# VectorE waits for GpSimd's row gathers, and the first routing phases move into both arms of a branch

**Profiler page.** The page is one execution under the profiler, slowest core; times in us unless marked ns, Lnnn a source line. Parts: engine busy times, 40 slices in busy tenths (PEclk is TensorE's granted clock), DMA queues, the critical chain, the costliest instruction groups (busy, mean ns, idle before and its releaser), DMA issues.

```text
span 891.0 us, 16210 instructions
## 1 busy us (share of the span) xinstructions
PE 778.6 (87%) x6032; PEld 729.8 (82%) x6033; DVE 427.9 (48%) x1058; ACT 278.0 (31%) x548; POOL 180.0 (20%) x130
## 2 busy tenths in 40 slices
PE   5999999347797979798999889999999999999991
PEld 3899898337797979787899879898989898989990
DVE  4244544783928365463402655454454545454411
ACT  3345654001121212111124313434343433343310
POOL 2000000040405050513110011222222222222212
PEclk9999999657988979797989989999999999999996
DMA  9930000050515234151856325455445454431212
GB/s 220 262 132 14 37 25 25 16 189 19 207 50 195 104 123 172 55 190 37 304 222 199 97 63 157 106 156 120 155 118 156 105 156 110 152 82 38 37 38 35
DMA packets 49272, 104.20 MB, mean 117 GB/s; under 512 B 19952, under 2 KB 22000, under 8 KB 49216
## 3 DMA queue, kind: packets, MB, share of 16 engines
q1 hardware_dynamic: 40096, 79.98, 27.4%
q0 software_dynamic: 9120, 23.45, 11.1%
HBM read 87.64 MB, written 16.30 MB: 117 GB/s over the span
## 4 chain that ended last, share of the span: by engine, by line
PE 72%; DVE 10%; POOL 6%; issue 4%; DMA 4%; DVEq 2%; ACT 1%; POOLq 0%; SPq 0%; ACTq 0%
PE PS L705 12%; PE PS L798 11%; PE PS L800 10%; PE PS L799 10%; POOL XE L420 5%; PE PS L535 5%; PE PS L717 5%; PE PS L498 4%; PE PS L515 3%; DVE arena L1268 3%; DMA XE<-routed_rows,TOKI 3%; DVE LISTED L1247 2%; PE PS L846 2%; PE PS L653 2%; PE PS L879 1%
## 5 line engine op out<-in xcount | busy, mean ns | idle before, releaser
L420 POOL DMA_INDIRECT XE<-routed_rows,TOKI x16 | 61.0, 3812 | 319.1 <-DVE TOKI L1256 316.3
L705 PE MATMUL PS<-XTm,W 128*128 128x192 f32 x512 | 108.8, 366 | 1.0 <-ACT XTm L961 0.7
L798 PE MATMUL PS<-XH,WS_A 128*128 128x416 f32 x256 | 93.2, 364 | 11.8 <-DVE HL L1363 8.7
L705 PEld LDWEIGHTS PS<-XTm,W 128*128 128x128 f32 x512 | 94.0, 213 | 1.6 <-issue 0.9
L798 PE MATMUL PS<-HH,WS_A 128*128 128x416 f32 x256 | 91.4, 357 | 0.0
L717 PE MATMUL PS<-HTm,W 128*128 128x192 f32 x512 | 89.7, 330 | 1.4 <-issue 1.4
L800 PE MATMUL PS<-XH,WS_A 128*128 128x416 f32 x256 | 90.9, 355 | 0.0
L799 PE MATMUL PS<-XL,WS_A 128*128 128x416 f32 x256 | 90.5, 354 | 0.0
L800 PE MATMUL PS<-HH,WS_B 128*128 128x416 f32 x256 | 90.3, 353 | 0.0
L799 PE MATMUL PS<-HL,WS_A 128*128 128x416 f32 x256 | 89.6, 350 | 0.0
L717 PEld LDWEIGHTS PS<-HTm,W 128*128 128x128 f32 x512 | 82.5, 190 | 2.3 <-issue 2.2
(11 more groups left out here) (243 smaller groups left out, 1325.0 us busy)
## 6 DMA issues: line engine op xcount, KB each, us to landing
W<-in_moe_w SPq DMA_DIRECT2D x16, 2048.0 KB, 12.0
W<-in_moe_w SPq DMA_DIRECT2D x64, 512.0 KB, 3.6
routed_rows<-X SPq DMA_DIRECT2D x12, 260.0 KB, 2.1
arena<-in_v SPq DMA_DIRECT2D x12, 256.0 KB, 6.1
out<-ZERO POOLq DMA_DIRECT2D x1, 3072.0 KB, 10.7
arena<-in_q SPq DMA_DIRECT2D x2, 1024.0 KB, 7.8
arena<-in_k SPq DMA_DIRECT2D x2, 1024.0 KB, 8.7
arena<-in_q SPq DMA_DIRECT2D x2, 512.0 KB, 5.0
```

The lines of the kernel that those rows point to most:

```text
L420: pool.indirect_dma_start(XE[:, k % 2, a, :], None, xs, bass.IndirectOffsetOnAxis(ap=TOKI[:, n:n + 1], axis=0))\
L705: ins = pe.matmul(bank(2 + f % 2, CAP), W[:, k % 2, f // 2, col], XTm[:, c, :], start=(c == 0), stop=(c == KD - 1))
L798: pe.matmul(acc, w_high, high, start=first, stop=False)
```

**Old kernel.**

| what | value |
|---|---|
| median of 3 runs | 883.27 us (881.02, 883.27, 892.33) |
| the profiled execution's own time | 892.69 us, its span 891.0 us |
| TensorE matmul busy | 778.6 us (87%) |
| VectorE busy | 427.9 us (48%) |
| GpSimd busy, all of it | 180.0 us; line 420 (16 gathers) 61.0 us |
| 0 to 150 us, attention | TensorE busy 138.84 us, granted clock 1.00 |
| 150 to 184 us, end of attention and phase 0 | busy 15.53 of 34 us, clock 0.68 |
| 184 to 225 us, phase 1 | busy 26.97 of 41 us, clock 0.68 |
| 265 to 306 us, one later phase (phases 2 to 6 are alike) | busy 35.40 of 41 us, clock 0.88 |
| 430 to 891 us, last experts and second mixture | busy 420.74 of 461 us |

**Task.**

```python
x = attention(q, k, v, n_sink, window)        # (1536, 512)
logits = x @ w_gate                           # first mixture, E = 8 experts, cap = N // E = 192
for idx in np.argsort(-logits.flatten()):     # greedy: the best pair (token, expert) first
    tok, e = idx // E, idx % E
    if assigned[tok] >= 0 or counts[e] >= cap:
        continue
    assigned[tok] = e; counts[e] += 1
for e in range(E):                            # each expert gets exactly its 192 tokens
    h = np.maximum(x[assigned == e] @ w1[e], 0)
    out[assigned == e] = h @ w2[e]
# second mixture: top 2 of 8 experts by noisy logits of out, their softmax as weights
```

**Patch.** GpSimd writes a memset to MARK after its two gathers and counts it on a new semaphore, `fetched`. VectorE makes fewer comparisons before it writes TOKI (4 `greater` blocks and the first `later` block, where it made 8 `greater` blocks), computes the one-hot columns after TOKI, and waits for `fetched` before it goes on with the comparisons. TensorE waits on a new semaphore `columns` before the first count step. Attention's two arms each now also hold phase 0 and the first half of phase 1, so that the end of the branch comes in phase 1. In the passes of the second mixture VectorE's weight conversions and the picking of the next rows stand one or two steps later.

```diff
                     pool.indirect_dma_start(XE[:, k % 2, a, :], None, xs, bass.IndirectOffsetOnAxis(ap=TOKI[:, n:n + 1], axis=0))\
                         .then_inc(row_loads[k % 2], 16)
+                pool.memset(MARK[:, k:k + 1], 0.0).then_inc(sm["fetched"], 1)
...
+                if t == 0:
+                    pe.wait_ge(sm["columns"], p + 1)
                 pe.wait_ge(sm["cmp"], p * NT + t + 1)
...
+            def first_routing():
+                first_total()
+                phase_lists(0)
+                phase_counts(0)
+                phase_lists(1)
+
+            pe.wait_ge(sm["narrow"], 1)
+            is_narrow = pe.value_load(narrow_i[0:1, 0:1], min_val=0, max_val=1)
+            with pe.If(is_narrow > 0):
+                narrow()
+                first_routing()
+            with pe.Else():
+                wide()
+                first_routing()
+            phase_counts(1)
+            for p in range(2, PHASES):
+                phase_lists(p)
+                phase_counts(p)
...
-                if p == 1:
-                    totals_kept()
-                    full_closed()
-                    full_expert(k)
-                    others_open()
-                    best_values()
-                    listed(k)
-                    best_columns()
-                    tokens(k)
-                else:
-                    best_values()
-                    totals_kept()
-                    if k >= 0:
-                        full_expert(k)
-                    best_columns()
-                    if k >= 0:
-                        listed(k)
-                for c in range(2):
-                    dve.wait_ge(sm["vrow"], p * 3 + c + 1)
-                    for t in range(c * third, (c + 1) * third):
-                        greater(t)
-                if k >= 1:
-                    tokens(k)
-                dve.wait_ge(sm["vrow"], p * 3 + 3)
+                if p == 0:
+                    best_values()
+                    totals_kept(p)
+                    best_columns()
+                elif p == 1:
+                    totals_kept(p)
+                    full_closed()
+                    full_expert(k)
+                    others_open()
+                    best_values()
+                    listed(k)
+                else:
+                    best_values()
+                    totals_kept(p)
+                    full_expert(k)
+                    listed(k)
+                dve.wait_ge(sm["vrow"], p * 3 + 1)
+                for t in range(third):
+                    greater(t)
+                dve.wait_ge(sm["vrow"], p * 3 + 2)
+                if k < 0:
+                    for t in range(third, 2 * third):
+                        greater(t)
+                dve.wait_ge(sm["vrow"], p * 3 + 3)
+                later(0).then_inc(sm["cmp"], 1)
+                if k >= 0:
+                    tokens(k)
+                    best_columns()
+                dve.sem_inc(sm["columns"], 1)
+                if k >= 0:
+                    dve.wait_ge(sm["fetched"], k + 1)
+                for t in range(1, NT):
+                    if t >= third and (k >= 0 or t >= 2 * third):
+                        ins = greater(t)
+                    ins = later(t) or ins
+                    ins.then_inc(sm["cmp"], 1)
+                    if t == 7:
+                        equal(p)
                 if k >= 0:
                     noise_rows(k)
...
+            def first_routing():
+                nothing_assigned()
+                compared(0)
+                assigned(0)
+                compared(1)
...
-                if more:
-                    convert(0, ex * 8 + 8 + 1)
                 for f in range(2, KF):
                     hidden_low(f, NP, sm["h2high"], t * KF + f + 1, sm["h2low"])
-                    if f == 2:
+                    if f == 3:
                         find_places(SLOT[:, :, ds(following, 1)], OFF[:, ds(t + 1, 1)], link_pass)
                         pick_lanes(slice(0, G // 2), G // 2)
-                    if f == 4:
+                    if f == 5:
                         pick_lanes(slice(G // 2, G), G // 2)
...
-                    if more and f % 2:
-                        convert(f // 2, ex * 8 + 8 + f // 2 + 1)
+                    if more and f % 2 == 0:
+                        convert(f // 2 - 1, ex * 8 + 8 + f // 2)
+                if more:
+                    convert(3, ex * 8 + 8 + 4)
```

More of the change, by code:

```diff
@@ L115, in build @@
         TOKI = sb("TOKI", [HC, G], I32)
+        MARK = sb("MARK", [1, E])
         TOKV = sb("TOKV", [HC, G, 2], BF16)
@@ L227, in build @@
             xe0 xe1 wa0 wa1 wb0 wb1 toki stage0 stage1 stage2 stage3 stage4 stage5 stage6 stage7 whigh wlow x1_ps x1_out
-            h1_ps h1_out y1_ps y1_out l2_ps l2_out r1_ps r1_out x2w expz lnu expd route_u route_d route_m rank picked picked_ps dve_pass xg0 xg1 xg2 xg3
+            h1_ps h1_out y1_ps y1_out l2_ps l2_out r1_ps r1_out x2w expz lnu expd route_u route_d route_m rank fetched columns picked picked_ps dve_pass xg0 xg1 xg2 xg3
             next_row token ctl gath x2_ps x2high x2low h2_ps h2high h2low y2_ps y2_out r2_ps yo_even yo_odd yscat""".split()
@@ L622, in wide @@
                         logits1(j - 1, (j - 1) % 2, 2 + (j - 1) % 2)
[L624 to L629, removed]
             row_loads = [sm["xe0"], sm["xe1"]]
@@ L737, in job_rows, with first_total, phase_lists @@
                     ins.then_inc(sm["r1_ps"], 1)
-            pe.wait_ge(sm["totb"], 1)
-            pe.matmul(PS[:, 7, 0:E], ones_b[:], TOTB[:], start=True, stop=True, skip_group_check=True).then_inc(sm["tot"], 1)
-            for p in range(PHASES):
+            def first_total():
+                pe.wait_ge(sm["totb"], 1)
+                pe.matmul(PS[:, 7, 0:E], ones_b[:], TOTB[:], start=True, stop=True, skip_group_check=True).then_inc(sm["tot"], 1)
+            def phase_lists(p):
                 k = p - 1
@@ L754, in _, with phase_counts @@
                     job_outputs(k - 1, 2)
+            def phase_counts(p):
+                k = p - 1
                 for t in range(NT):
@@ L949, in _ @@
             is_narrow = act.value_load(narrow_i[0:1, 0:1], min_val=0, max_val=1)
[L950 to L953, removed]
             def spread_best(p):
@@ L957, in spread_best @@
                     act.activation(VROW[:, c * 512:(c + 1) * 512], bank(V_BANKS[c]), ACT.Copy).then_inc(sm["vrow"], 1)
+            with act.If(is_narrow > 0):
+                narrow()
+                spread_best(0)
+            with act.Else():
+                wide()
+                spread_best(0)
             def turned_rows(k, half):
@@ L989, in _ @@
                 k = p - 1
-                spread_best(p)
+                if p:
+                    spread_best(p)
                 if k >= 1:
@@ L1209, in wide, with nothing_assigned @@
                     dve.tensor_copy(L0[:, j, :], bank(2 + j % 2, E)).then_inc(sm["lg_out"], 1)
[L1211 to L1223, removed]
+            def nothing_assigned():
+                dve.wait_ge(sm["lg_out"], NT)
+                dve.sem_inc(sm["attended"], 1)
+                dve.wait_ge(sm["const"], NCONST)
+                link(dve.memset(UNA[:], 1.0))
+                link(dve.memset(ASG[:], 0.0))
+                link(dve.tensor_copy(LM[:], L0[:]))
+                link(dve.tensor_copy(OPEN[:], first[:]))
             def pick_expert(k):
@@ L1262, in _ @@
             third = NT // 3
-            for p in range(PHASES):
-                k = p - 1
[L1266 to L1289, removed]
-                if p == 1:
-                    totals_kept()
@@ new lines, in greater, with later, equal @@
+            def greater(t):
+                n = (t + 1) * P
+                return dve.tensor_scalar(CMP[:, t, 0:n], VROW[:, 0:n], V[:, t:t + 1], None, ALU.is_lt)
+            def later(t):
+                n = (t + 1) * P
+                if n == N:
+                    return None
+                return dve.tensor_scalar(CMP[:, t, n:N], VROW[:, n:N], V[:, t:t + 1], None, ALU.is_le)
+            def equal(p):
+                dve.tensor_tensor(EQ.rearrange("p (t n) -> p t n", t=NT), VROW.rearrange("p (t n) -> p t n", t=NT),
+                                  bc(V[:], P), ALU.is_equal).then_inc(sm["eq"], 1)
+                dve.wait_ge(sm["eq"], p + 1)
+                dve.tensor_tensor(EQD.rearrange("p (t n) -> p t n", t=NT), EQ.rearrange("p (t n) -> p t n", t=NT),
+                                  mid(upto[:], NT), ALU.mult).then_inc(sm["eqd"], 1)
@@ new lines, in best_values, with totals_kept, best_columns @@
+            def best_values():
+                link(dve.tensor_reduce(V[:], LM[:], AX.X, ALU.max))
+                dve.sem_inc(sm["best"], 1)
+            def totals_kept(p):
+                dve.wait_ge(sm["tot"], p + 1)
+                dve.tensor_scalar(TOTB[:], bank(7, E), 1.0 / P, None, ALU.mult).then_inc(sm["totb"], 1)
+            def best_columns():
```

(41 more changed lines are left out.)

**Predicted.** The prediction took TensorE's wait for gathered rows, through GpSimd's slow first gather, as the bound. Savings of about 21, 7, 8, 3 and 0 to 1 us made about 39 us, giving 844 us, range 832 to 860.

**Outcome.** Run time went down by 6.9%.

| | before | changed |
|---|---|---|
| median | 887.3 us (881.02 to 892.33, 4 runs) | 825.71 us (820.79 to 830.54, 4 runs) |
| ratio of the times | | 0.9309, 95% interval 0.9217 to 0.9401 |
| the profiled execution, its span | 892.69 us, 891.0 us | 826.92 us, 825.2 us |

The change saves about 62 us between the medians, 6.9%. Over all runs on record the executions of the kernel before fall into two groups, 879.7 to 884.9 us and 890.5 to 893.2 us; the profiled one, 892.69 us, is of the longer group.

What follows compares the result with a forecast made beforehand.

Steps and rivals of the forecast that it cites:

- the term for the passes: Second mixture's passes: moving the weight conversions later was forecast to save 0 to 1 us.
- The first gather of a phase is slow because GpSimd is kept out while VectorE compares, not by itself: Routing phases 1 to 6: the first gather's 7.21 us (10.10 in phase 1) read as GpSimd kept out during VectorE's comparisons.
- The strongest way to the other side: Counter-case: 7.21 us is GpSimd's own cost under weight traffic; six phases lose 3 us each, about 900 us.
- The change works by holding the comparisons back: Routing phases: comparisons wait until both gathers are issued, so the first gather falls from 7.21 to about 1.2 us.
- Size for phases 1 to 6: Forecast saving in routing phases 1 to 6, from TensorE's shorter waits for gathered rows and its faster clock.
- 21 us of waits: Phases 2 to 6: TensorE's 4.3 us wait for the gathered rows goes in each, about 21 us.
- 7 us for phase 1: Phase 1: the whole shift of the rows counts, perhaps 7 us of 8.9, as weights load at the same time.
- 8 us of clock: Layer-1 matmuls after the stop run faster without it: 1.5 us or a little more in five phases, about 8 us.
- VectorE's later end of the comparisons costs nothing: Routing phases: comparisons end about 3 us later, but TensorE needs the last block only behind seven layer-1 steps; nothing counted.
- The branch: 3 us: End of attention's branch: the 3.46 us VectorE loses move under an existing wait, saving 3 us.

**Why the prediction was right or wrong.**

The main cause of the measured gain: the first gather instruction of each routing phase is no longer held up by VectorE's comparisons. It took 7.2 us (10.1 in phase 1) and takes 1.0 us. TensorE's wait for the gathered rows fell from 29.8 us in all to 2.9 us, and with the shorter idle time its clock dropped to 1.2 GHz less often; phases 1 to 6 took 204.9 instead of 244.0 us. That is 39.1 of the 53 us that the two traces differ by behind attention; 8.7 us more came from the reordered passes of the second mixture, 3.7 us up to the first gather, 3 of them from the branch, and 1.5 us in the last two experts. The step of the prediction that failed is the term for the passes, put at 0 to 1 us without a row behind it.

- *The first gather of a phase is slow because GpSimd is kept out while VectorE compares, not by itself.* Right. With nothing but a wait of VectorE for the gathers added to the kernel before, the gather took 0.93 us, and the kernel took 0.973 (0.963 to 0.983) of the time. The strongest way to the other side, that 7.2 us is the gather's own cost beside the weight loads, is refuted by the same run.
- *The change works by holding the comparisons back.* Wrong as the reason for the gain. The wait does free the gather (with it alone phases 1 to 6 were 17.3 us shorter), but it is not what the changed kernel owes its gain to. The changed kernel without that wait had phases as long as with it (205.3 and 204.9 us), and without the wait and with the columns ahead of TOKI again it was not slower either (201.2 us; the whole time 0.926 of the kernel before, interval 0.917 to 0.936, against 0.931, 0.922 to 0.940). The new order of VectorE's operations is enough. The one-hot columns moved behind TOKI, alone in the kernel before, brought 30.6 us of the 39.1 in phases 1 to 6: the first gather then takes 0.97 us, beside five short operations. In that kernel TensorE still waited 2.13 us at the first count step of phase 2, and in the changed one, where the first `later` block comes ahead of TOKI, it did not wait there; that this makes up most of the rest is read from the timelines and was not tried by itself.
- *Size for phases 1 to 6: 21 us of waits, 7 us for phase 1, 8 us of clock, 36 together.* Nearly right: 39.1 us. Phase 1 gave 6.5 us (42.9 to 36.4), phases 2 to 6 gave 32.5 us where 29 were counted. In a later phase the idle time fell by 5.0 us, where 4.3 were counted (the other 0.67 us is the wait at the first count step), and the matmuls' busy time by 3.0 us where the clock stayed up, where 1.5 were counted; in every second phase the clock still fell, which gave 2.8 us back. The working had a slip that changed nothing: a first gather 6 us shorter, a second one 0.9 us shorter and TOKI 1.2 us earlier are 8 us, not 7, and either is more than the 4.3 us that count.
- *VectorE's later end of the comparisons costs nothing.* Right: counted from TensorE's list products of phase 2, the comparisons end 15.5 us later before and 18.2 us later in the changed kernel, and still no count step waited, and TensorE was busy 32.4 of 33 us.
- *The branch: 3 us.* Right: with the first phases put behind it again, in one run, the stretch up to the first gather was 3.0 us longer, with a pause of 3.21 us on VectorE.
- *The passes of the second mixture: 0 to 1 us.* This is the step that failed. It was 8.7 us between the two traces, and 11.4 us (376.9 to 365.5) in the kernel before with only the passes reordered; over eleven traces the mean of that stretch was 375.7 us with the old order and 367.1 us with the new one. The price stood in the trace of the kernel before: of 11.8 us of idle time ahead of the passes' first product (line 798), 8.7 us in eight waits were ended by HL, the low part of the hidden layer that VectorE writes. In the old order VectorE made a 1.23 us weight conversion ahead of the HL that TensorE needed next; with only the passes reordered that wait went to 0, and in the changed kernel to 1.7 us.
- *The range.* 844 us was 883 less 39. With the 53 us that the traces show behind attention the same sum gives 830 us, below the range of 832 to 860. Of the 14 us between them about 8 are the passes, 3 the phases, 1.5 the last two experts and 0.7 the stretch up to the first gather. The medians differ by more, 61.6 us (887.3 less 825.7), and the rest fits what attention varies by: it took 157.5 us in the profiled execution before and 144.7 us after, and the change alters nothing in it. With attention of nearly the same length (145.2 us) the kernel before, with nothing but a memset added that nobody waits for, took 881.2 us in one run, 54.3 us more than the changed kernel's profiled 826.92.

What stays open: why the same first gather takes 7.2 us in the kernel before and 1.36 us beside comparisons of the same kind when the first later block, the columns directly ahead of TOKI, the fewer greater blocks ahead of TOKI, the memset and the new semaphore count between TOKI and the comparisons are all there. The memset, the first later block and the fewer greater blocks were each tried alone and did not free it (7.22, 6.35 and 9.46 us). What VectorE runs behind TOKI is not the difference: with the first later block alone ahead of TOKI the gather started 0.36 us into the same comparison (1280 columns, then 1152) as in the quick case, and took 6.35 us instead of 1.36. Combinations of the three, the columns directly ahead of TOKI, and the semaphore count alone were not tried.

**What to carry to other kernels.**

When a GpSimd gather takes many times its shortest duration, look at what VectorE runs beside it, and try another order of VectorE's operations before a wait that makes VectorE idle: here short dependent operations behind the write of the index list brought 30.6 us in six phases, a wait 17.3 us. Read the gather's duration after each try, since small parts of an order can leave it held up. Where a change also moves small things in a loop of eight passes, read the idle time ahead of the loop's first matmul and what ended it, over all passes: that number is the term of the sum. Compare stretches between common marks before comparing whole times, since an untouched stretch can differ by more than the effect in question.

**What the runs showed of the hardware.**

**A gather can stand still over many VectorE instructions.** In the kernel before and in three kernels that shifted its surroundings, the first gather of phase 2 ended 0.79 or 0.80 us after VectorE's equality operation had ended, that is past 7, 8 or 12 comparisons without a turn. The equality operation keeps GpSimd out as well: in the kernel with the columns ahead of TOKI and no wait, a scatter that started 0.15 us into it took 2.43 us and ended 0.83 us behind it, where the shortest scatter of that kind takes 0.94 us. The Trainium skill, SBUF — State Buffer, section "Who interferes with whom", has VectorE in its two-port modes and GpSimd exclude each other from a shared port pair, each for a whole instruction; that they exclude each other agrees with the gather's 0.93 us beside an idle VectorE and 7.2 us beside a busy one. That page's section "A bandwidth-pool intuition that's wrong (but worth ruling out)" has the loser blocked until the VectorE instruction's end plus about 115 ns; here the first gather of the kernel before was not let in at the ends of eight comparisons, while with the columns alone behind TOKI the second gather took 1.66 to 1.68 us in phases 2 to 6 beside the same row of comparisons, and with the columns ahead of TOKI and no wait the first one, 1.36 us, was let in behind one comparison. So that rule fits this last case and not the slow one.

**Attention runs at either clock at first, and for how long differs between executions.** Eight value matmuls in attention took 1.60 us in the profiled execution of the kernel before and 0.84 us in that of the changed kernel at nearly the same time, in the chains of the two:

```profile
31.47 1.60 PE PS L535 x8
```

```profile
31.78 0.84 PE PS L537 x8
```

The granted clock shows 1.00 in both there, so in this stretch that column does not tell the levels apart; the matmuls do. The first record of the clock in a trace comes 53 us after the start in the kernel before, 52 us in the changed kernel without its wait, and 22 to 31 us in the nine others, whether they were built from the kernel before or from the changed one. Attention took 157.5 and 156.9 us in those two and 142.8 to 147.4 us in the nine. The whole times of the kernel before spread over 13.6 us (879.67 to 893.24), about as much as attention does in the traces; that the one comes from the other is not shown, since only one execution of that kernel was traced. The Trainium skill, TensorE: Matmul & The Clock Gate, section "What's actually happening", has the throttled clock as the default that activity lifts. The doubled durations at the start agree; but in the kernel before TensorE was busy all of the 37.9 us from 15 us to the first record at 52.9 us, so activity was there for long before the clock rose, and why it rose so late is open.
